# Attention results stored by ScalarE's queue, first values loaded by it, and the last two row blocks interleaved differently

### What is the reference?

```python
# 1. sparse attention: 2 batches x 8 heads, 768 positions, 64 features per head
k_sum = k.reshape(B, H, nb, 32, D).max(axis=3)     # one key per block of 32
v_sum = v.reshape(B, H, nb, 32, D).mean(axis=3)
scores_l = where(abs(i - j) < 16, scale * q @ k.T, -1e9)
scores_s = scale * q @ k_sum.T + log(32)
x = softmax(concat(scores_l, scores_s)) @ concat(v, v_sum)
# 2. mixture of 8 experts, one per token, 512 -> 1024 -> 512
xc = x[x @ w_skip > 0]
e = argmax(xc @ w_gate)
out = x;  out[x @ w_skip > 0] = xc + gate * (relu(xc @ w1[e]) @ w2[e])
# 3. dense layer 512 -> 2048 -> 512
h = out @ w_in
g = where(h >= 1, h, where(h <= -1, 0, (h + 1)**2 / 4))
return g @ w_out
```

### Which lines change?

SyncE no longer loads the value windows of pairs 0 to 2 nor the first block of plain values: ScalarE issues them between its first copies. ScalarE also issues the stores of pairs 0 to 6, after the exponentials of the second step behind the pair; only the last store stays with SyncE. EARLY gives out 11 weight pieces instead of 14 (none in pairs 1 to 3), and GAP 5 instead of 4. At the end of a block of the dense layer, the first two row tiles of the last chunk but one are multiplied before the wait for the last chunk.

```diff
-EARLY = (0, 1, 1, 1, 1, 2, 4, 4)
+EARLY = (0, 0, 0, 0, 1, 2, 4, 4)
-GAP = 4
+GAP = 5
...
             load_k(0)
             load_q(0)
-            load_v(0)
             load_k(1)
             load_q(1)
-            load_vn(0)
             sp.dma_start(wgs_sb[:, 0:DC * (EXP + 1)], wgs.rearrange("p c n -> p (c n)")).then_inc(wgs_in, 16)
-            load_v(1)
             load_q(2)
...
-                if pair == 0:
-                    load_v(2)
...
-                sp.wait_ge(x_done, 3 * (pair + 1))
-                sp.dma_start(x_rows[b * SEQ:(b + 1) * SEQ, c * P:(c + 1) * P].rearrange("(t p) n -> p t n", p=P),
-                             x_pair[:, pair % 2, :, :]).then_inc(x_stored[pair % 2], 16)
+                if pair == PAIRS - 1:
+                    sp.wait_ge(x_done, 3 * PAIRS)
+                    sp.dma_start(x_rows[b * SEQ:(b + 1) * SEQ, c * P:(c + 1) * P].rearrange("(t p) n -> p t n", p=P),
+                                 x_pair[:, pair % 2, :, :]).then_inc(x_stored[pair % 2], 16)
...
+            def store_x(pair):
+                b, c = pair // DC, pair % DC
+                act.wait_ge(x_done, 3 * (pair + 1))
+                act.dma_start(x_rows[b * SEQ:(b + 1) * SEQ, c * P:(c + 1) * P].rearrange("(t p) n -> p t n", p=P),
+                              x_pair[:, pair % 2, :, :]).then_inc(x_stored[pair % 2], 16)
...
             mark_queries(0)
             first_windows(0)
+            load_v(0)
+            act.dma_start(v_nat[:, :, :].rearrange("p t n -> p (t n)"), vN[0, :, :]).then_inc(vn_in, 16)
             mark_queries(1)
+            load_v(1)
             mark_queries(2)
+            load_v(2)
             for i in range(QUADS + 3):
                 if i < QUADS:
                     exp(i)
+                if i % 3 == 2 and 5 <= i < QUADS + 2:
+                    store_x(i // 3 - 1)
...
             def down2_end(tb):
                 pe.wait_ge(split_done, F2C)
+                pe.wait_ge(glo_done, F2C * tb + F2C + 1)
+                for i in range(2):
+                    down2_rows(F2C - 2, i)
                 pe.wait_ge(glo_done, F2C * tb + F2C + 2)
                 for i in range(SUBT):
-                    down2_rows(F2C - 2, i)
+                    if i >= 2:
+                        down2_rows(F2C - 2, i)
                     down2_rows(F2C - 1, i).then_inc(rows_done, 1)
```

More of the change, by code:

```diff
@@ L716, in route_exp, with load_v @@
                 s.activation(r_exp[:, :, :], r_dif[:, :, :], ACT.Exp).then_inc(rexp_done, 1)
+            def store_x(pair):
[3 more added lines that the diff above has]
+                              x_pair[:, pair % 2, :, :]).then_inc(x_stored[pair % 2], 16)
+            def load_v(pair):
+                act.dma_start(v_sb[0:WINDOW, pair, :, :].rearrange("p b n -> p (b n)"), vW[pair, :, :]).then_inc(v_in[pair], 16)
             act.wait_ge(const_steps, 4)
```

### What did one profiled run look like?

One profiled execution on the slowest core, in us unless ns is written; L12 is line 12 of the kernel. 1 busy time (PEld: TensorE's weight loads), 2 busy tenths in 40 slices (PEclk: granted clock), 3 DMA queues, 4 the chain that ended last, 5 costly groups with the idle time before them and its releaser, 6 DMA issues.

```text
span 487.9 us, 10467 instructions
## 1 busy us (share of the span) xinstructions
PE 449.4 (92%) x3871; PEld 337.0 (69%) x3871; DVE 225.5 (46%) x556; ACT 191.6 (39%) x407; POOL 113.3 (23%) x161
## 2 busy tenths in 40 slices
PE   7788987779999887899999999999999999999983
PEld 7677775665444443488888888788888878888862
DVE  6676866635222221656555653443324534333331
ACT  9565644002222211644555543433233434333330
POOL 7755553033344435220000000400010030000003
PEclk9999999889999998999999999999999999999998
DMA  8999995807999998640000100300010020000002
GB/s 236 242 321 326 263 285 200 294 17 250 402 411 400 361 388 327 219 180 1 1 1 13 32 0 0 129 0 0 0 43 0 0 86 0 0 0 0 0 0 86
DMA packets 29090, 67.26 MB, mean 138 GB/s; under 512 B 3400, under 2 KB 9552, under 8 KB 29056
## 3 DMA queue, kind: packets, MB, share of 16 engines
q1 hardware_dynamic: 25792, 58.73, 35.5%
q0 software_dynamic: 3264, 8.06, 4.9%
HBM read 60.03 MB, written 7.73 MB: 139 GB/s over the span
## 4 chain that ended last, share of the span: by engine, by line
PE 54%; ACT 1%; DVE 1%; issue 1%; POOL 0%; POOLq 0%; ACTq 0%
PE bank L1512 9%; PE bank L1514 9%; PE bank L1513 9%; PE bank L1526 9%; PE bank L1527 9%; PE bank L1528 9%; PE bank L1486 1%; POOL out L646 0%; DVE x_sb L1131 0%; POOLq L365 0%; DVE act_g L1166 0%; DVE clipped L1164 0%; DVE glo L1168 0%; ACT act_g L795 0%; ACT ghi L802 0%
## 5 line engine op out<-in xcount | busy, mean ns | idle before, releaser
L1526 PE MATMUL bank<-w_r,ghi 128*128 128x512 f32 x192 | 76.6, 399 | 1.5 <-DVE glo L1168 1.5
L1512 PE MATMUL bank<-x_sb,w_r 128*128 (+1 forms) x192 | 75.8, 395 | 1.1 <-DVE x_sb L1131 1.1
L1514 PE MATMUL bank<-x_sb,w_r 128*128 (+1 forms) x192 | 75.8, 395 | 0.0
L1513 PE MATMUL bank<-x_sb,w_r 128*128 (+1 forms) x192 | 75.8, 395 | 0.0
L1527 PE MATMUL bank<-w_r,ghi 128*128 128x512 f32 x192 | 75.8, 395 | 0.0
L1528 PE MATMUL bank<-w_r,glo 128*128 128x512 f32 x192 | 75.7, 394 | 0.0
L1166 DVE TENSOR_TENSOR act_g<-act_g,clipped 128x512 f32<-128x512 f32 x48 | 33.3, 694 | 76.5 <-ACT clipped L796 73.7
L795 ACT ACTIVATE act_g<-bank,minus_c 128x512 f32<-128x512 f32 x48 | 33.0, 687 | 85.2 <-DVE clipped L1164 82.4
L1168 DVE TENSOR_TENSOR glo<-act_g,ghi 128x512 fp32r<-128x512 f32 x48 | 33.2, 692 | 44.5 <-ACT ghi L802 43.1
L802 ACT ACTIVATE ghi<-act_g 128x512 fp32r<-128x512 f32 x48 | 30.4, 632 | 47.4 <-PE bank L1528 27.5
L646 POOL DMA_INDIRECT out<-stage,perm x12 | 11.8, 986 | 142.9 <-ACT stage L788 139.8
(11 more groups left out here) (206 smaller groups left out, 617.2 us busy)
## 6 DMA issues: line engine op xcount, KB each, us to landing
w_f<-w SPq DMA_DIRECT2D x64, 512.0 KB
v_sb<-vW SPq DMA_DIRECT2D x8, 585.0 KB, 7.3
w_f<-w_in SPq DMA_DIRECT2D x8, 512.0 KB, 7.7
w_f<-w_out SPq DMA_DIRECT2D x8, 512.0 KB, 7.9
k_raw<-kT SPq DMA_DIRECT2D x8, 400.0 KB, 7.0
q_sb<-qT SPq DMA_DIRECT2D x16, 192.0 KB, 9.4
x_rows<-x_pair SPq DMA_DIRECT2D x8, 384.0 KB, 6.5
v_nat<-vN SPq DMA_DIRECT2D x3, 780.0 KB, 9.0
```

The source lines that it names most:

```text
L1512: mm(bank[f % 2][:, :], hi, x_hi, start=(c == 0), stop=False)
L1513: mm(bank[f % 2][:, :], hi, x_lo, start=False, stop=False)
L1514: last = mm(bank[f % 2][:, :], lo, x_hi, start=False, stop=(c == DC - 1))
L1526: mm(bank[4 + i][:, :], hi, w_hi, start=(f == 0), stop=False)
```

### How long did it take before?

| what | before |
|---|---|
| time, median of 3 runs (range) | 490.23 us (488.06 to 494.0) |
| the profiled execution's own time | 489.88 us |
| its span | 487.9 us |
| TensorE busy | 449.4 us (92%) |
| VectorE, ScalarE, GpSimd busy | 225.5, 191.6, 113.3 us |
| last scores of attention (L1231) begin | 79.4 us |
| last store of attention issued | 86.81 us |

### Faster or slower?

New time over old: 1.0059, so slower.

The changed kernel is slower: ratio 1.0059 to the kernel before, with a 95% interval of 1.0033 to 1.0084. Its median over 26 runs is 495.3 us, beside 492.5 us for the kernel before over as many runs: +2.8 us. The ratios in this text are taken from fast runs alone, without those that a slower state of the chip had lengthened; the medians are over all runs. The first three runs of the kernel before (490.23 us) had come out about 2 us low. The profiled execution of the changed kernel took 494.2 us, with a span of 492.2 us.

The account below looks back on a forecast made before the run. The prediction saw the change act in attention, the first 90 us, and at the very end, with experts unaffected: opening +2.0, loop +1.4 and -3.3, end -0.7, sum -0.6 us, so 489.6 us, within 486.0 to 493.0 in 8 of 10 cases.

Parts of the forecast that it names:

- the opening's: Start of attention: first value windows about 3 us later, four issues on ScalarE delay exponentials and block means; +2.0 us.
- The zero for the experts: Experts stage: weights run well ahead of the matrix work, so two weight pieces fewer before the gap cost nothing.
- a rival, for the keys: Attention: value loads and stores sharing transfer engines hold the keys; 8 us cost, 498 us; slower by over 2%: chance 0.04.
- The keys: Attention loop: keys of pairs 4 and 6 land earlier; about half of GpSimd's 7.1 us waits reaches the end, -3.3 us.
- The stores on ScalarE: Attention loop: seven store issues of about 0.4 us delay ScalarE's copy of transposed probabilities; half of 2.7 us, +1.4 us.
- The end: Before the last row block: six matmuls move into TensorE's 1.50 us idle gap; about half counts, -0.7 us.
- the sum: Whole kernel: +2.0 +1.4 -3.3 -0.7 = -0.6 us, so 489.6 us; within 2%: chance 0.92.
- the base: Whole kernel: the time of the kernel before, 490.23 us in its first three runs, under the forecast of 489.6 us.

### Why was the prediction wrong?

The forecast was no change that 2% would show, -0.6 us, with the time between 486.0 and 493.0 us. Measured was +0.59% (0.33 to 0.84%), 495.3 us. The step that failed is the opening's: it was priced as four issues on ScalarE's queue (+2.0 us), while the data themselves came late (+3.64 us in the trace). The zero for the experts failed too (+3.50 us). The main cause is the new opening, the four loads of values on ScalarE's queue. With this opening alone in the kernel before, the kernel took 1.0057 (1.0018 to 1.0096) times the time of before; with this opening alone undone in the changed kernel, 0.9991 (0.9948 to 1.0033) times. Inside the opening, the first values are asked for later, and three of the loads, 1950 KB that are not needed yet, share the transfer engines with these first values and with the keys of pair 2. These keys landed at 22.9 to 25.5 us in the five executions with such loads on ScalarE's queue, and at 20.3 to 21.5 us in the three with the old opening, although the five had issued them earlier (6.3 to 7.7 us instead of 8.1 to 8.3). The scores of step 3 start at 15.51, 15.84 and 15.61 us in the three executions with the old opening, and at 19.15, 20.26 and 20.81 us in three with the new one and nothing added to it. How this late start reaches the end is not shown: two runs brought step 3 forward by 1.56 us (dummy matmuls in the idle time) and 2.10 us (the first load back on SyncE) and still took 1.0069 and 1.0053 times the time of before, and a second execution of the kernel before issued its last store of attention at 91.90 us, later than the changed kernel's 90.18.

Point by point:

- *The opening, forecast at +2.0 us: the direction was right, the reason wrong, the size little more than half.* The prediction let four issues of ScalarE push the exponentials and the block means back; that the first load is asked for later it noted (about 3 us) and gave no cost of its own, and the sharing of the transfer engines it named only as a rival, for the keys. The exponentials began only 0.55 us later (9.31 instead of 8.76 us). The data were late: the first value windows were issued 1.69 us later (4.25 instead of 2.56 us), took longer to land (7.3 us instead of 6.2, and up to 9.3 in another execution with the same opening), and TensorE idled 2.47 us for them, so that the means began 2.78 us later (11.67 instead of 8.89 us). With that load alone back on SyncE it still took 8.1 us to land. Behind the idle time the granted clock read 0.66 from 10 to 20 us, part of it at 1.2 GHz, and the matmuls of the means took 2.82 us instead of 1.56; dummy matmuls in the idle time kept them at 1.56 and shortened the way from the start of the means to the scores of step 3 from 7.48 to 6.22 us (6.62 in the kernel before). Together +3.64 us in the trace of the changed kernel.
- *A second queue did not bring a faster opening.* In the first 20 us the kernel before moved 217 and 264 GB/s, the changed one 219 and 278: the sum is nearly the same, only the order of arrival changed. The Trainium skill, page "DMA: Bandwidth & Descriptors", section "Issuing engines are not separate DMA queues", says that transfers begun by different engines run on the same 16 DMA engines and interleave. The trace agrees: the same load, issued at the same time by the same queue, landed in 8.1 us instead of 6.2 with ScalarE's three loads beside it.
- *The keys, forecast at -3.3 us as half of GpSimd's waits for them: the waits went, the size is not borne out.* GpSimd's waits for keys fell from 7.13 to 0.80 us as forecast, but from the scores of step 3 to those of step 18 only 1.45 us were gained. With the old opening and the new places of the weights this stretch took 45.34 us beside 46.15 and 49.57 in two traces of the kernel before, which differ by more than the gain.
- *The stores on ScalarE, forecast at +1.4 us for their issue: the wrong cost.* Their issues take 0.37 to 0.40 us and run beside activations (27.94 us, beside exponentials from 27.93 us); no wait for them shows. What shows is the burst that SyncE, no longer held by a finished pair, sends out: ten weight pieces from 62.13 us, beside which the store of a pair landed 11.6 us after its issue and VectorE waited 1.80 us for the buffer. With the weights of the last two pairs held back that wait was gone and steps 18 to 23 took 16.07 us instead of 18.57, but the end of attention, counted from step 18, came only 0.18 us sooner (26.15 instead of 26.33 us), with TensorE's granted clock at 0.57 from 83 to 87 us. What the burst costs at the end of attention stays open.
- *The end, forecast at -0.7 us for six matmuls moved into TensorE's wait before the last row block: right.* The idle time of 1.50 us before the last row block went, and from the first matmul of the dense layer to the end it is 1.07 us less (281.16 instead of 282.23). The three executions without the new end took 281.91 to 282.27 us here, the five with it 280.83 to 281.21.
- *The experts, forecast at 0 because their weights would run well ahead of the matrix work: this step failed, and its cause stayed open.* The stage took 99.10 and 97.76 us in the kernel before and 99.57 with the new opening alone, but 101.4 to 103.8 us in all five kernels with the new places of the weights and the new stores. In four of these five TensorE pauses 1.4 to 2.2 us among the matmuls of an early expert tile, with no wait that the profile names; the fifth has no such pause and still took 102.18 us. Whether the places of the weights, the stores or the order that follows from them does it was not isolated. It fits that undoing the opening brought the time back to that of before and not below it: in that trace the stretch from step 3 to step 18 took 0.81 us and the dense layer 1.40 us less than in the first trace of the kernel before, and the experts 2.64 us more.

One more step failed beside the sum: the base. Three runs gave 490.23 us for the kernel before, and 26 gave 492.5; even the forecast difference of -0.6 us would have ended at 491.9.

### What carries over to other kernels?

Before moving loads to a second queue, see whether the first one is short of issue time or of transfer rate: here, with the busy share of the transfer engines at 1.03 to 1.04 from 10 to 20 us in both kernels, the second queue only changed the order of arrival, and loads needed late delayed those needed first. One queue in the order of need was the better opening, and TensorE lost its clock over the wait as well. One trace on each side does not locate a loss of 3 us: take a second one of the same kernel, and trust only the stages that differ by more than the two do. A queue that is freed of its waits sends on what stands behind them; look where that burst goes.

### What did the runs show of the hardware?

In all three executions of the new opening with nothing added, TensorE sat idle (2.47, 4.25 and 4.81 us) before the first means, and these then took 2.82 us instead of 1.56, with a granted clock of 0.66 from 10 to 20 us. With the first load back on SyncE it sat idle there for 2.29 us, the means took 1.56 us, and the clock stayed at 1.00. The same load, issued at 2.55 or 2.56 us by SyncE, landed in 6.0, 6.2 and 6.5 us with all early loads on one queue, and in 8.1 us with three of them on ScalarE's. In the changed kernel an issue of a transfer by ScalarE (0.37 to 0.47 us) ran beside its activations instead of between them; with the first load back on SyncE one issue took 1.49 us.
